# Row scales of the attention probabilities in two groups of row blocks instead of four

**Trace summary.** The page is one execution under the profiler, slowest core; times in us unless marked ns, Lnnn a source line. Parts: engine busy times, 40 slices in busy tenths (PEclk is TensorE's granted clock), DMA queues, the critical chain, the costliest instruction groups (busy, mean ns, idle before and its releaser), DMA issues.

```text
span 1152.1 us, 18040 instructions
## 1 busy us (share of the span) xinstructions
PE 1109.2 (96%) x5872; PEld 927.4 (80%) x5872; DVE 648.2 (56%) x1317; ACT 496.9 (43%) x912; POOL 575.7 (50%) x381
## 2 busy tenths in 40 slices
PE   5999999999799999999999998999989999999987
PEld 3888888887688888888888888988878888888876
DVE  6999999996464246236325635453354344333355
ACT  4777877786322232223233333333333243233343
POOL 4666656666344444444343437644344444444464
PEclk8999999999899999999999999999999999999999
DMA  5222222233323233333323234432232342242252
GB/s 121 66 52 49 59 64 54 48 92 84 109 85 108 83 109 95 96 99 92 106 85 110 83 110 138 128 110 92 91 127 91 99 138 91 93 144 92 92 171 67
DMA packets 188677, 110.11 MB, mean 96 GB/s; under 512 B 65888, under 2 KB 168288, under 8 KB 188512
## 3 DMA queue, kind: packets, MB, share of 16 engines
q1 hardware_dynamic: 186528, 105.42, 31.4%
q10 hardware_dynamic: 2112, 4.19, 1.0%
HBM read 104.86 MB, written 4.72 MB: 95 GB/s over the span
## 4 chain that ended last, share of the span: by engine, by line
PE 84%; ACT 5%; issue 4%; DVE 4%; SPq 1%; ACTq 0%; DVEq 0%; DMA 0%; POOL 0%; POOLq 0%
PE psum L424 27%; PE psum L425 26%; PE psum L426 26%; ACT prob L977 3%; PE psum L399 2%; PE psum L487 2%; PE psum L459 2%; DVE hid_l L893 1%; DVE hid_h L890 1%; ACT pT_h L953 1%; ACT qlast_h L939 1%; DVE prob L769 0%; ACT y L1079 0%; SPq L311 0%; DVE pT_l L760 0%
## 5 line engine op out<-in xcount | busy, mean ns | idle before, releaser
L1219 POOL TENSOR_TENSOR w_s<-w_stage,w_s 128x1024 fp32r<-128x1024 f32 (+1 forms) x140 | 403.6, 2884 | 460.3 <-ACT w_s L1037 460.3
L1037 ACT CAST w_s<-w_stage 128x1024 fp32r<-128x1024 f32 (+1 forms) x140 | 172.8, 1235 | 271.9 <-PE psum L426 267.1
L424 PE MATMUL psum<-xs,w_s 128*128 (+1 forms) x640 | 249.3, 389 | 0.3 <-issue 0.3
L425 PE MATMUL psum<-xs,w_s 128*128 (+1 forms) x640 | 249.1, 389 | 0.0
L426 PE MATMUL psum<-xs,w_s 128*128 (+1 forms) x640 | 249.1, 389 | 0.0
L1059 ACT ACTIVATE sig<-psum 128x512 f32<-128x512 f32 (+1 forms) x140 | 77.7, 555 | 281.4 <-PE psum L426 281.4
L886 DVE TENSOR_TENSOR hid<-psum,sig 128x512 f32<-128x512 f32 (+1 forms) x80 | 50.8, 635 | 192.8 <-ACT sig L1059 192.8
L880 DVE TENSOR_TENSOR gated<-psum,sig 128x512 f32<-128x512 f32 (+1 forms) x60 | 38.2, 637 | 206.1 <-ACT sig L1059 206.1
L424 PEld LDWEIGHTS psum<-xs,w_s 128*128 128x128 f32 x640 | 120.2, 188 | 25.3 <-issue 0.5
L426 PEld LDWEIGHTS psum<-xs,w_s 128*128 128x128 f32 x640 | 120.2, 188 | 25.1
L425 PEld LDWEIGHTS psum<-xs,w_s 128*128 128x128 f32 x640 | 120.1, 188 | 24.7
(11 more groups left out here) (110 smaller groups left out, 1869.5 us busy)
## 6 DMA issues: line engine op xcount, KB each, us to landing
w_stage<-in_moe_w_out_dram SPq DMA_DIRECT2D x140, 256.0 KB, 3.0
w_stage<-in_moe_w_in_dram SPq DMA_DIRECT2D x80, 256.0 KB, 2.7
w_stage<-in_moe_w_gate_dram SPq DMA_DIRECT2D x60, 256.0 KB, 3.0
w_stage<-in_moe_w_val_dram SPq DMA_DIRECT2D x60, 256.0 KB, 3.4
q_in<-in_q_dram SPq DMA_DIRECT2D x32, 128.0 KB, 2.4
k_in<-in_k_dram SPq DMA_DIRECT2D x32, 128.0 KB, 2.5
v_in<-in_v_dram SPq DMA_DIRECT2D x32, 128.0 KB, 2.4
out_dram<-y ACTq DMA_DIRECT2D x4, 1024.0 KB, 4.3
```

What stands on the lines that cost most here:

```text
L424: nc.tensor.matmul(dst, ah, bh, start=start, stop=False, skip_group_check=True)
L425: nc.tensor.matmul(dst, ah, bl, start=False, stop=False, skip_group_check=True)
L1037: nc.scalar.copy(w_h[:, slot, a:b], w_stage[slot][:, a:b]).then_inc(w_hi, 1)
L1219: nc.gpsimd.tensor_tensor(w_l[:, slot, a:b], w_stage[slot][:, a:b], w_h[:, slot, a:b], ALU.subtract).then_inc(w_split, 1)
```

**Old kernel.**

| what | before |
|---|---|
| median of 3 runs | 1157.01 us (1155.56 to 1157.14) |
| span of the profiled execution | 1152.1 us |
| TensorE busy (share of the span) | 1109.2 us (96%) |
| VectorE busy | 648.2 us (56%) |
| ScalarE busy | 496.9 us (43%) |
| GpSimd busy | 575.7 us (50%) |
| 60 to 100 us: TensorE, VectorE, ScalarE, GpSimd busy | 39.51, 36.94, 31.63, 25.01 us of 40 |
| GpSimd multiplying probabilities by the scales | 89.5 us, 144 instructions |

**Reference program.**

```python
B, H, S, D = 4, 8, 576, 64
scores = scale * q @ k.T                 # causal mask, per head
a = exp(scores - scores.max(-1))
a /= a.sum(-1) + 1e-09
local = a @ v
q_p = where(q > 0, q, exp(q) - 1) + 1
mem_out = (q_p @ M_prev) / (q_p @ z_prev + 1e-06)
g = sigmoid(beta)                        # per head
x = g * mem_out + (1 - g) * local        # -> 2304 x 512
x = (silu(x @ w_gate) * (x @ w_val)) @ moe_w_out
h = x @ moe2_w_in
out = (h * sigmoid(1.702 * h)) @ moe2_w_out
```

**Modification.** The units are put into two groups, 0 to 4 and 5 to 8, instead of four of three, two, two and two units. VectorE's three small steps are thus run twice a pair instead of four times, and stand at other places among its maxima and splits; GpSimd waits for two scales a pair instead of four.

```diff
-ROW_GROUPS = [(0, 3), (3, 5), (5, 7), (7, 9)]
+ROW_GROUPS = [(0, 5), (5, 9)]
...
                 make_norm(m, 3)
                 lo(3)
-                row_scale(m, 0, 0)
                 max_unit(m, par, 3)
-                row_scale(m, 0, 1)
                 max_unit(m, par, 4)
-                row_scale(m, 0, 2)
                 lo(4)
                 max_unit(m, par, 5)
-                row_scale(m, 1, 0)
                 max_unit(m, par, 6)
-                row_scale(m, 1, 1)
+                row_scale(m, 0, 0)
                 lo(5)
-                row_scale(m, 1, 2)
+                row_scale(m, 0, 1)
                 if not final:
                     lo_k(m + 1, 1 - par)
+                row_scale(m, 0, 2)
                 max_unit(m, par, 7)
-                row_scale(m, 2, 0)
                 max_unit(m, par, 8)
-                row_scale(m, 2, 1)
                 lo(6)
-                row_scale(m, 2, 2)
                 for step in range(3):
-                    row_scale(m, 3, step)
+                    row_scale(m, 1, step)
...
                 scale_phi(m, par)
-                scale_rows(m, par, 0)
-                for group in (1, 2, 3):
+                for group in range(len(ROW_GROUPS)):
                     scale_rows(m, par, group)
```

**Outcome.** New time over old: 1.0126, so slower.

The changed kernel takes 1170.95 us (median of four runs, 1167.8 to 1172.44) against 1156.28 us of the kernel before (1155.41 to 1157.14) on the same chip: a ratio of 1.0126, 95% interval 1.0109 to 1.0143, or 14.7 us more.

What follows compares the result with a forecast made beforehand. TensorE was taken to bound the attention stage, with VectorE right beside it. A delay of 0.6 us in each of 15 pairs, with the gain swallowed by the wait, gave 1157 + 9 = 1166 us, range 1156 to 1173.

Steps and rivals of the forecast that it cites:

- about 1 us of slack: Before the change, GpSimd ends its nine multiplications at 191.43 us, and TensorE transposes the first two columns at 192.40.
- the gain ahead of it: TensorE's stops for row maxima before blocks 1 and 0 go: some 0.6 us in each of 15 pairs.
- 5.65 us of merged work: GpSimd's nine multiplications follow one another without a gap after the late first scale, from 187.7 to 193.35 us.
- the handover of 0.2 us: Time from the first scale being ready on VectorE at 187.5 us to GpSimd's start at 187.7.
- a further hold of the memory product: The memory product behind the transposes also needs GpSimd's next operation, so the 0.6 us delay repeats in every pair.
- the delay of a pair: TensorE's second four transposes wait for the last multiplied unit until 193.45 instead of about 192.85 us, 0.6 us later.
- the 9 us forecast: Loss of the whole kernel from the transposes' delay repeated in every pair: 15 x 0.6 = 9 us.
- TensorE's two stops for row maxima: Stops of 0.37 and 0.39 us in a middle pair should both go, ending unit 6's maximum about 0.6 us sooner.
- 1.9 us between unit 6's maximum and the first scale: On VectorE, two low parts (0.67 and 0.75 us) and three small steps put the first scale at 187.5 us.
- The strongest counter-case: GpSimd's small multiplications run shorter and the first scale comes earlier, so no wait arises: about 1148 us; chance of faster 0.15.

**Why the prediction was right, and where its size was off.**

**The main cause.** The change puts the scale of the first units (row blocks of the probabilities) behind five exponentials, and its three small steps on VectorE between and behind two long splits. GpSimd, which before worked its nine multiplications off in three pieces ahead of need, now starts late and has them all in one stretch of 5.70 us, with the low parts of M and of v and a product with z queued behind. TensorE waits for it twice in each head pair, for the last multiplied unit and for the low part of v, and a pair takes 17.33 us instead of 16.42: 15 x 0.92 = 13.8 us of the 14.7 us measured. The loop through the low part of v is the longer one and sets the time. What shows the cause: with only the first group's three small steps moved ahead of the two splits, and two groups kept, GpSimd started 0.88 us sooner behind the last row maximum ahead of it (unit 6's), the pair took 16.46 us and the kernel 1159.87 us against 1155.27 of before. With four groups restored but the first scale left late, it stayed at 1169.3 us.

**The direction and the mechanism were right.** The prediction said that GpSimd, with about 1 us of slack before, would become the engine that TensorE waits for, and that the gain ahead of it would vanish in that wait. The trace shows the wait by name: TensorE's transposes idle 0.61 us until GpSimd's multiplication. The forecast 5.65 us of merged work was nearly exact (5.70), and so was the handover of 0.2 us (scale ready at 197.44, first multiplication at 197.65). It named the low part of M as a further hold of the memory product; no wait of TensorE for that shows.

**The term that was mis-sized is the delay of a pair: 0.6 us forecast, 0.92 us measured.** The prediction followed GpSimd's chain up to the transposes and to the memory product behind them, and stopped there. Behind the multiplications GpSimd also makes the low part of M (0.46 us), the product with z (1.57 us) and the low part of v (1.71 us), in this order, and TensorE's first product with v needs the last of them. Before, TensorE never waited for it; after, it idles 0.40 us there in a middle pair. With the low part of v cut to an eighth of its columns this second wait was gone, the pair took 16.90 us, and the last attention output came at 299.41 us instead of 304.59. That kernel has the loop that the prediction had summed, since its chain of waits goes from the multiplications straight to the transposes: 16.90 - 16.42 = 0.48 us a pair against the 0.6 us forecast, and 1162.84 us for the kernel, 7.6 us above before, against the 9 us forecast. The other 0.43 us a pair are the term left out: 15 x 0.43 = 6.5 us, where the timed loss fell from 14.7 to 7.6 us and the attention stage ended 5.2 us sooner. That GpSimd's queue cannot let the low part of v pass the work ahead of it is the order seen in all the traces here; the Trainium skill, PSUM — Partial Sum Buffer, section "Engine vs sequencer instructions", says that the queues of ScalarE, VectorE and GpSimd are strictly first in, first out, and the trace agrees.

**The gain was there, but smaller than forecast.** The prediction gave 0.6 us a pair for TensorE's two stops for row maxima. They did shrink, from 0.37 and 0.39 us to 0.17 and 0.20. With the multiplications cut to eight columns each, so that GpSimd held nobody up, the pair took 16.04 us: a gain of 0.38 us, and 1149.57 us for the kernel against 1155.27. The stops are idle time of TensorE's weight load, and the forecast took nearly all of it as time lost. What went is (0.37 - 0.17) + (0.39 - 0.20) = 0.39 us. What stayed cost nothing: with the multiplications cut, gaps of 0.17 and 0.20 us stand at the same two places, and by the profile TensorE's matmuls are busy in 180.00 of 180 us there.

**The first scale came a little sooner than forecast.** The prediction put 1.9 us between unit 6's maximum and the first scale; measured were 1.48 us (195.96 to 197.44), since the small steps overlap with the splits. By the forecast's own sum this takes 0.42 us off the delay, and the smaller gain puts 0.22 us back: 0.6 - 0.42 + 0.22 = 0.40 us, near the 0.48 measured with the low part of v cut. That the forecast came so near there was in part luck, since two of its terms were off in opposite directions.

**The strongest counter-case did not come.** It was that GpSimd's small multiplications, freed of VectorE's traffic, would run shorter. The two of 128 columns did, from 740 to 373 ns on average. But those of 384 columns rose from 589 to 1022 ns, and the sum was the same.

What stays open: with the first scale early the kernel still took 4.6 us more than before. Of that, 2.1 us are there at the end of attention (292.16 us against 290.08), where TensorE still waited 0.4 us a pair for the low part of v; the rest lies behind it, where the profiled runs differ by up to 4.6 us (862.0 to 866.6) without a cause that is shown. A still earlier first scale would hardly bring out the 5.7 us: GpSimd had by then to stop 0.21 us for the second scale, which comes behind the last exponentials. This is read from that run's rows and was not tried.

**What to carry to other kernels.**

Merging small steps into fewer groups saves the engine that makes them, but the first result of a group then comes with the last of its inputs, and the engine behind it gets its work late and in one piece. Before merging, follow the consumer's whole queue round the loop, not only to the first instruction that somebody waits for: what lies behind the merged work in the same queue is delayed with it. A short producer step (here 0.2 us) belongs ahead of long work (here splits of 0.7 us) in program order when another engine has several microseconds to do on its result.

**What the runs showed of the hardware that was not expected.**

GpSimd's time for the nine multiplications stayed the same when the work moved: 2.08 + 1.15 + 2.42 = 5.65 us in three pieces before, 5.70 us in one piece after. What moved is which of them is slow. Before, the 128-column ones took 740 ns on average, and the slow one ran beside VectorE's last step of phi (L711, which reads q and phi, both in SBUF). After, the two steps on phi (L705 and L711, 182.28 to 183.88 us) fall beside the two 384-column ones (182.32 to 184.34). In the last pair of the changed kernel, where no phi is made, the nine took 4.83 us. By form, before (40 to 300 us), then in the changed kernel between 60 and 240 us and in its last pair (278 to 291 us); count, busy us, mean ns:

```profile
L1190 POOL TENSOR_SCALAR prob<-prob,rowscale 128x128 f32<-128x128 f32 x30 | 21.9, 740 | 0.0
...
L1184 POOL TENSOR_SCALAR prob<-prob,rowscale 128x384 f32<-128x384 f32 x22 | 22.2, 1022 | 0.0
...
L1184 POOL TENSOR_SCALAR prob<-prob,rowscale 128x128 f32<-128x128 f32 x22 | 7.9, 373 | 0.0
...
L1184 POOL TENSOR_SCALAR prob<-prob,rowscale 128x384 f32<-128x384 f32 x2 | 1.2, 595 | 0.0
```

So where VectorE's work on phi meets the multiplications, they take 5.70 us a pair instead of 4.83, or 0.87 us more; with the first scale early it was 0.65 us (3.21 + 2.27 = 5.48). The Trainium skill, SBUF — State Buffer, section "Who interferes with whom", says that a VectorE instruction with two inputs in SBUF contends with a GpSimd instruction that reads SBUF; the trace agrees, with 1022 against 595 ns for the same multiplication.

A VectorE step was long beside GpSimd as well. Before, the first small step of the first group (three columns) took 0.62 us, from 182.57 to 183.19 us, while GpSimd's scaling of phi ran from 181.91 to 183.17. In the changed kernel the same step on five columns, with GpSimd idle, took 0.17 us (the first two rows are of before, the last of the changed kernel):

```profile
181.91 1.26 POOL L1164 TENSOR_TENSOR phi_s<-phi,phi_r 128x640 f32<-128x640 f32 x1 [3.28 <-DVE phi_r L730]
182.57 0.62 DVE L780 TENSOR_SCALAR rowsum<-rowsum 128x3 f32<-128x3 f32 x1
...
195.88 0.17 DVE L780 TENSOR_SCALAR rowsum<-rowsum 128x5 f32<-128x5 f32 x1
```

The step of three columns here took as long as the GpSimd instruction that it met had left to run (0.60 us). That it is held until GpSimd's instruction ends is read from these times, not shown by a run of its own.
